# Attention ahead of two feed-forward stages: turned rows loaded two tiles ahead, output weight among the tiles, row split and logit-weight products at its end

## What was changed

- The turned rows of a tile are issued two tiles ahead of its `kv` rows in the load queue, where they stood directly ahead of them.
- The turned output weight is loaded in 8 pieces beside the tiles of chunks 1 to 4, with another layout in memory, where three loads stood behind all tiles.
- In a tile TensorE does the state read before the update, and the bonus product and its turning come after the tile's matmuls; ScalarE takes the last tile's `y` first, and stores it one tile after instead of two; VectorE scales `kst` one tile ahead.
- The logit-weight products come after the last tile, into another bank; their turning and their split are in the first step of the feed-forward block.
- The split of the first group's rows and a first Tanh are at the end of the attention block, and the warm-up matmuls at the seam are gone.

```diff
...
@@ -127,11 +128,19 @@
                 eng.dma_start(xg_sb, x_dram[g].rearrange("(a p) t -> p a t", p=P)).then_inc(xg_loaded, 16)
 
 
+            xT_h = sbf("xT_h", [P, 2 * KD * B * P], F32R)
+            xT_l = sbf("xT_l", [P, 2 * KD * B * P], F32R)
+            xT_h_made = ff_mem.enter_context(nc.semaphore("xT_h_made"))
+            xT_l_made = ff_mem.enter_context(nc.semaphore("xT_l_made"))
+            wl_done = ff_mem.enter_context(nc.semaphore("wl_done"))
+            table_in = sbf("table_in", [P, 1])
             xt_sb = sbf("xt_sb", [P, B, PAIRS, P])
             xt_stored = [ff_mem.enter_context(nc.semaphore(f"xt_stored{i}")) for i in range(B)]
             attention(nc, krT, kv, w, u_cols, w_in, w_outT, emb, tau, x_dram, load_group, xt_sb, xt_stored,
-                      ident, consts, rtau, bank7, win_h, win_l, w_logit)
-            turn_gates = feed_forward(nc, x2_dram, xg_sb, load_group, xg_loaded, xt_sb, xt_stored, ident, consts, bank7, win, w_ex, w_out, w_logit,
+                      ident, consts, rtau, bank7, win_h, win_l, xg_sb, xg_loaded, xT_h, xT_l, xT_h_made, xT_l_made,
+                      wl_done, table_in)
+            turn_gates = feed_forward(nc, x2_dram, xg_sb, load_group, xg_loaded, xT_h, xT_l, xT_h_made, xT_l_made,
+                         wl_done, table_in, xt_sb, xt_stored, ident, consts, bank7, win, w_ex, w_out, w_logit,
                          sumsq, w12, w12_h, w12_l, rows_sb, get_row, put_row, expert_at, ends_at, gathered,
                          first_loaded)
         experts(nc, x2_dram, out, w_ex, w12_h, w12_l, ident, bank7, rows_sb, get_row, put_row, gate, expert_at, ends_at, gathered,
...
@@ -268,6 +272,17 @@
 
         win_h_flat = win_h.rearrange("p a f -> p (a f)")
         win_l_flat = win_l.rearrange("p a f -> p (a f)")
+        woT_flat = woT_sb[:, :, :].rearrange("p a f -> p (a f)")
+        WO_PIECES = 2 * (CH - 2)
+        WO_PIECE = KD * FF // WO_PIECES
+
+        def wo_piece(c, b):
+
+            return woT_flat[:, bass.ds((2 * (c - 1) + b) * WO_PIECE, WO_PIECE)]
+
+        def xT_part(x, a):
+
+            return x[:, a * B * P:(a + 1) * B * P]
 
 
         with nc.Block() as block:
@@ -278,32 +293,40 @@
                     for s in range(2):
                         sp.dma_start(decay[s * HI:s * HI + D, 0, :], w[s]).then_inc(decay_in, 16)
 
-                def load(c, last=False):
+                def load_turned(c, b):
+                    n = B * c + b
+
+                    wait(sp, scaled, n - B + 1)
+                    wait(sp, rk_made, n - B + 1)
+                    if is_first(c):
+                        sp.dma_start(krT_sb[0:ROWS, b, :, :, :], krT[c, b]).then_inc(loadedT[b], 16)
+                    else:
+                        for s in range(2):
+                            rows = slice(s * HI, s * HI + D)
+                            sp.dma_start(krT_sb[rows, b, :, :, :], krT[c, b, rows, :]).then_inc(loadedT[b], 16)
+
+                def load(c, last):
                     for b in range(B):
                         n = B * c + b
-
-                        wait(sp, scaled, n - B + 1)
-                        wait(sp, rk_made, n - B + 1)
-                        if isinstance(c, int):
-                            sp.dma_start(krT_sb[0:ROWS, b, :, :, :], krT[c, b]).then_inc(loadedT[b], 16)
-                        else:
-                            for s in range(2):
-                                rows = slice(s * HI, s * HI + D)
-                                sp.dma_start(krT_sb[rows, b, :, :, :], krT[c, b, rows, :]).then_inc(loadedT[b], 16)
-                        if isinstance(c, int) and b == 0:
-                            sp.dma_start(u_sb[0:ROWS, :, :], u_cols).then_inc(u_in, 16)
-                            sp.dma_start(emb_sb[:, :], emb).then_inc(emb_in, 16)
-                            sp.dma_start(rtau[:, 0:1], tau.to_broadcast([P, 1])).then_inc(tau_in, 16)
 
                         wait(sp, summed, n - B + 1)
                         sp.dma_start(kv_sb[:, b, :, :], kv[c, b]).then_inc(loaded[b], 16)
                         if b >= 2:
                             wait(sp, low_made, 2 * c + b - 3)
                             sp.dma_start(raw[:, b - 2, :], w_in[c, b - 2]).then_inc(raw_loaded[b - 2], 16)
-
-                over(sp, CH, load)
-                for a in range(KD):
-                    sp.dma_start(woT_sb[:, a, :], w_outT[a]).then_inc(wo_loaded, 16)
+                        elif not is_first(c) and not last:
+                            sp.dma_start(wo_piece(c, b), w_outT[(c - 1), b]).then_inc(wo_loaded, 16)
+                        if b + 2 < B:
+                            load_turned(c, b + 2)
+                        elif not last:
+                            load_turned(c + 1, b + 2 - B)
+
+                load_turned(0, 0)
+                sp.dma_start(u_sb[0:ROWS, :, :], u_cols).then_inc(u_in, 16)
+                sp.dma_start(emb_sb[:, :], emb).then_inc(emb_in, 16)
+                sp.dma_start(rtau[:, 0:1], tau.to_broadcast([P, 1])).then_inc(tau_in, 16)
+                load_turned(0, 1)
+                chunks(sp, load)
 
                 for b in range(B):
                     sp.wait_ge(x_stored[b], 2 * 16 * 2)
@@ -397,10 +420,16 @@
                     for b in range(B):
                         n = B * c + b
 
+                        if b > 0:
+                            take(c, b - 1)
+                        elif not is_first(c):
+                            take(c - 1, B - 1)
                         act.wait_ge(bonus_turned, n + 1)
                         wait(act, bv_made, n - 1)
                         act.activation(bonus[:, b % 2, :, :], turned_ps.rearrange("p (q r) -> p q r", q=PAIRS)[:, :, 0:2],
                                        ACT.Copy).then_inc(bonus_taken, 1)
+                        if not last or b + 1 < B:
+                            keep_bonus(n + 1)
 
                         act.wait_ge(loaded[b], 16 * (c + 1))
                         act.wait_ge(bonus_taken, n + 1)
@@ -414,32 +443,22 @@
                                                          v_sb[:, b, head_at(q, r)], ACT.Copy,
                                                          scale=bonus[:, b % 2, q, r:r + 1])
                         last_bv.then_inc(bv_made, 1)
-                        if b > 1:
-                            store(c, b - 2)
-                        elif not isinstance(c, int) or last:
-                            store(c - 1, B + b - 2)
                         if b > 0:
-                            take(c, b - 1)
-                        elif not isinstance(c, int) or last:
-                            take(c - 1, B - 1)
-                        if not last or b + 2 < B:
-                            keep_bonus(n + 2)
+                            store(c, b - 1)
+                        elif not is_first(c):
+                            store(c - 1, B - 1)
                         if b >= 2:
                             wait_apart(act, passed_act, (raw_loaded[b - 2], 16 * (c + 1)))
                             act.activation(piece_of(c, b - 2, win_h_flat), raw[:, b - 2, :], ACT.Copy).then_inc(high_made, 1)
 
                 keep_bonus(0)
-                keep_bonus(1)
                 chunks(act, chunk)
-                act.wait_ge(wl_done, 1)
-                act.activation(wlT[:, :], upd[:, :], ACT.Copy).then_inc(wl_taken, 1)
-                store(CH - 1, B - 2)
+                act.wait_ge(xg_loaded, 16)
+                for a in range(KD):
+                    act.activation(xT_part(xT_h, a), xg_sb[:, a, :], ACT.Copy).then_inc(xT_h_made, 1)
                 take(CH - 1, B - 1)
                 store(CH - 1, B - 1)
-                act.wait_ge(wl_turned, 1)
-                act.activation(w_logit[:, :, :].rearrange("p (j t) e -> p t j e", j=B),
-                               scores[0][0][:, :].rearrange("p (t j e) -> p t j e", t=B, j=B)[:, :, :, 0:E],
-                               ACT.Copy).then_inc(wl_placed, 1)
+                act.activation(table_in[:, :], ident[:, 0:1], ACT.Tanh)
 
             @block.vector
             def _(dve):
@@ -523,16 +542,15 @@
                             dve.wait_ge(scored, 2 * n + s + 1)
                             dve.tensor_tensor(am[:, b % 2, s, :], scores[b % 2][s][:, :], mask[:, :],
                                               ALU.mult).then_inc(masked, 1)
-                        if is_first(c) and b == 0:
-                            scale_t(0, 1)
                         if b + 2 < B:
                             scale(c, b + 2)
-                            if not last:
-                                scale_t(c, b + 2)
                         elif not last:
                             scale(c + 1, b + 2 - B)
-                            if not isinstance(c, int) or c + 1 < CH - 1:
-                                scale_t(c + 1, b + 2 - B)
+                        if not last:
+                            if b + 1 < B:
```

(128 more changed lines are left out.)

## What the kernel has to compute

```
B, H, S, D = 4, 8, 768, 48
# attention with a decaying state, for every t of S
state = zeros(B, H, D, D)
cur   = einsum('bhd,bhe->bhde', u * k_t, v_t)
y_t   = einsum('bhd,bhde->bhe', r_t, state + cur)
state = w * state + einsum('bhd,bhe->bhde', k_t, v_t)
x = y.transpose(0, 2, 1, 3).reshape(B * S, H * D)          # 3072 x 384
# first feed-forward
h = x @ w_in                                               # 384 x 2048
x = (h - tanh(h)) @ w_out                                  # 2048 x 384
# routed feed-forward, 8 experts, the best one taken
logits = normalised(x) @ normalised(expert_emb).T / tau
out = gate * (relu(x @ w1[e]) @ w2[e])                     # 384 x 1024 x 384
```

## Where the time went without the edit

| what | value |
|---|---|
| median of 3 runs | 877.85 us (877.67 to 878.06) |
| profiled execution, its own time | 879.36 us |
| span of the profile | 877.6 us |
| PE busy | 845.4 us (96%) |
| DVE busy | 560.9 us (64%) |
| ACT busy | 482.7 us (55%) |
| POOL busy | 279.6 us (32%) |
| DMA | 180.00 MB, mean 205 GB/s |

### Profiler output for the unedited kernel

How to read it: one execution, slowest core, us unless ns; L and a number is a source line. 1 busy time by engine, 2 the same in 40 slices (tenths; PEclk the granted TensorE clock), 3 DMA queues, 4 the chain that set the end, 5 groups by cost and what they waited for, 6 DMA issues and landing times. The chain is left out here.

```text
span 877.6 us, 19154 instructions
## 1 busy us (share of the span) xinstructions
PE 845.4 (96%) x5584; PEld 744.3 (85%) x5585; DVE 560.9 (64%) x888; ACT 482.7 (55%) x1072; POOL 279.6 (32%) x319
## 2 busy tenths in 40 slices
PE   6999989999999999999999999999999999999995
PEld 5777757888998999899899899889899889989984
DVE  6788927999999999999999997711211211121120
ACT  3666746666877876876876866233332333333231
POOL 4445521222443343443334322122222232222211
PEclk8999999999999999999999999999999999999998
DMA  7898973114777867867877796498876566601100
GB/s 201 233 247 218 258 256 106 46 50 146 261 229 245 295 224 237 310 219 241 300 233 231 253 315 236 127 332 323 319 271 219 207 247 212 233 33 46 43 2 1
DMA packets 97881, 180.00 MB, mean 205 GB/s; under 512 B 9627, under 2 KB 24109, under 8 KB 97456
## 3 DMA queue, kind: packets, MB, share of 16 engines
q1 hardware_dynamic: 83888, 163.94, 56.9%
q0 software_dynamic: 3968, 10.82, 3.6%
q10 hardware_dynamic: 9984, 4.72, 2.2%
HBM read 114.96 MB, written 65.86 MB: 206 GB/s over the span
## 5 line engine op out<-in xcount | busy, mean ns | idle before, releaser
L1107 POOL TENSOR_TENSOR ew_l<-ew_raw,ew_h 128x512 fp32r<-128x512 f32 x96 | 126.6, 1325 | 215.2 <-DVE poly L1309 210.8
L1024 PE MATMUL y_ps<-wout_h,g_h 128*128 128x392 f32 x384 | 132.0, 344 | 4.0 <-ACT x_sb L1217 3.6
L1025 PE MATMUL y_ps<-wout_l,g_h 128*128 128x392 f32 x384 | 130.6, 340 | 0.0
L1026 PE MATMUL y_ps<-wout_h,g_l 128*128 128x392 f32 x384 | 130.4, 340 | 0.0
L1462 DVE TENSOR_TENSOR ex_hT_l<-e_bank,ex_hT_h 128x512 fp32r<-128x512 f32 x62 | 40.0, 686 | 125.1 <-ACT ex_hT_h L1618 125.1
L1024 PE MATMUL h_ps<-xT_h,win 128*128 (+1 forms) x288 | 113.7, 395 | 1.7 <-DVE diff L1290 1.6
L1025 PE MATMUL h_ps<-xT_l,win 128*128 (+1 forms) x288 | 113.4, 394 | 0.0
L1026 PE MATMUL h_ps<-xT_h,win 128*128 (+1 forms) x288 | 112.9, 392 | 0.0
L1197 ACT ACTIVATE g_h<-poly 128x512 fp32r<-128x512 f32 x96 | 61.1, 636 | 86.5 <-DVE poly L1309 86.0
L1618 ACT ACTIVATE ex_hT_h<-e_bank 128x512 fp32r<-128x512 f32 x62 | 33.8, 598 | 120.0 <-PE e_bank L1532 116.0
L1497 POOL DMA_INDIRECT out_dram<-ex_o_sb,put_i x31 | 31.0, 1001 | 204.3 <-ACT ex_o_sb L1602 204.3
(11 more groups left out here) (186 smaller groups left out, 1836.3 us busy)
## 6 DMA issues: line engine op xcount, KB each, us to landing
ew_raw<-in_w SPq DMA_DIRECT2D x96, 256.0 KB, 3.2
w_h<-ew_h SPq DMA_DIRECT2D x96, 256.0 KB, 3.5
w_l<-ew_l SPq DMA_DIRECT2D x96, 256.0 KB, 2.7
w_ex<-w_h SPq DMA_DIRECT2D x14, 1536.0 KB
w_ex<-w_l SPq DMA_DIRECT2D x14, 1536.0 KB
kv_sb<-in_kv SPq DMA_DIRECT2D x24, 384.0 KB, 4.4
krT_sb<-in_krT SPq DMA_DIRECT2D x40, 192.0 KB, 4.2
x_dram<-xt_sb ACTq DMA_DIRECT2D x48, 96.0 KB, 3.2
```

Source lines behind the costliest of these rows:

```text
L1024: pe.matmul(out, lh, rh, start=start, stop=False)
L1025: pe.matmul(out, lh, rl, start=False, stop=False)
L1026: return pe.matmul(out, ll, rh, start=False, stop=stop)
L1107: pool.tensor_tensor(ew_l[:, slot, :], raw, ew_h[:, slot, :].bitcast(F32), ALU.subtract).then_inc(ew_l_made, 1)
```

## Measured

New time over old: 0.9891, so faster.

The changed kernel takes 869.21 us (median of 5 runs, 865.36 to 870.02) against 877.85 us before, a ratio of 0.9891 with a 95% interval of 0.9859 to 0.9923. The profiled execution took 869.91 us, its span is 868.1 us.

What follows compares the result with a forecast made beforehand. The prediction took TensorE to bound the attention tiles nearly alone, loads close behind, and a serial chain to follow at the first feed-forward step. It summed 877.85 - 6.7 (end and seam) - 2.0 (tiles) = 869.2 us, range 863.5 to 874.5.

Steps and rivals of the forecast that it cites:

- TensorE bounds the tiles nearly alone, with the loads close behind: Attention tiles, 60 to 120 us: TensorE busy 28.73 of 30 us from 60 to 90, DMA share 0.85, then 0.95.
- The tiles' term, 2.0 us net: Inside the attention tiles: 5 us gained from shorter waits for multiplied rows, less 3 us charged for the output weight.
- The waits of 7.0 us for the multiplied rows: TensorE's four waits before the bonus product; earlier rows and a later bonus product should take most, say 5 us.
- The 3 us charged for the output weight among the tiles: 3 MB sharing busy DMA queues, worth 11 to 13 us of transfer, mostly in gaps; 3 us charged against the tiles.
- The end of attention and the seam, 6.7 us: Last tile to VectorE's first subtraction: 5.5 us to the first feed-forward matmul, 1.5 us more, less 0.3 us logit split.
- just starts earlier: Feed-forward stage behind attention: it only starts earlier, so the gains of 6.7 and 2.0 us come off the whole time.
- The sum, 8.7 us: Whole kernel: 6.7 us from end and seam and 2.0 us from the tiles, taken off 877.85 us to give 869.2.
- The slower way, tiles bound by DMA that take all 11 us of the added transfer: Attention tiles: the added transfer outweighs the gain at the end and gives 880 us; chance of slower overall 0.07.

## Review

### Why the prediction was right in its sum and wrong in its parts

The main cause of the measured gain is the start of attention: the changed load order and the changed order inside a tile, together or either alone, bring the first tile's sum some 2 us forward and let the loads run on behind it. With these two alone the kernel took 868.63 us where the kernel before took 876.41 on the same chip (ratio 0.9909), and the whole change took 867.09 there (0.9894). With both undone and everything else new it took 875.65 us, a ratio of 0.9970 to its own kernel before.

What the traces show of the chain is this. TensorE had the bonus products of tiles two and three ahead of the first tile's own matmuls, each waiting for that tile's multiplied rows (2.32 and 1.59 us), so the first sum came at 20.81 us. The load of the fifth tile's `kv` waits for that sum, and the loads behind it in the list waited with it: 11.6 us in the kernel before. The DMA engines ran half empty from 20 to 25 us (share 0.55). Loading turned rows two tiles ahead shortens the waits for them and puts them in front of the held `kv` load; doing the tile's matmuls first takes them out from behind the second of those waits. With only the products reordered the first sum was at 18.69 us, the DMA share from 20 to 25 us 0.93 and the fifth tile at 34.76 us; with only the loads reordered 18.55, 1.04 and 35.91 us; with neither 20.40, 0.48 and 39.84 us. Either one is enough, so undoing one costs nothing that can be measured.

How much of this is the half-empty stretch itself is not shown. TensorE was busy throughout from 20 to 30 us in the kernel before. It was the fourth tile that came late (35.33 us against 29.77), because the product for the sixth tile stood ahead of it and waited 1.87 us for GpSimd; and GpSimd had first waited 4.79 us for ScalarE's part of the split of `w_in`, with the sixth tile's rows already there at the end. In the profile with both orders as before and the rest new it waited 0.29 us for these rows as well. So the late first sum and the order of the lists count beside the held loads.

The start is the largest part of the gain, not all of it. The kernel with the tiles alone is 3.7 us ahead of the kernel before at the fifth tile and 8.3 at the 23rd (4.7 and 6.4 us against the profile of that kernel with more warm-up matmuls in the routing); the shorter undisturbed tile gives 0.14 us each time behind the start.

Point by point:

- TensorE bounds the tiles nearly alone, with the loads close behind. This was read from 60 us on, where it holds: the undisturbed tile takes 4.38 us in the kernel before (sums at 77.63, 82.00 and 86.38 us) and 4.24 us in the changed one (63.19, 67.43, 71.67), and the shorter one comes from the new order of TensorE's products: with the loads two tiles ahead but the old order it stayed at 4.38 us. It missed the first 35 us, where loads, GpSimd and TensorE hold each other, and there the time was to be had. This is the step that failed.
- The tiles' term, 2.0 us net. Measured with the tiles alone: 7.8 us (876.41 to 868.63). The waits of 7.0 us for the multiplied rows fell to 0.9 us, somewhat more than the 5 us forecast, but they are not the gain: other waits came in their place (2.5 us for the scaled rows, 2.3 us ahead of `y` products), so that up to 110 us TensorE's waits fell from 10.1 to 8.4 us only. The rest is clock (13.6 us at half before the last tiles against 6.8) and the shorter tile, and the tiles' term had neither.
- The 3 us charged for the output weight among the tiles was about right. The 23rd sum was at 113.27 us with the weight among the tiles and at 111.52 in the kernel with the tiles alone. With the weight put back behind all tiles the last score product came 3.4 us earlier, and 0.8 us was lost up to the first subtraction instead of won, since the first group's rows queued behind the weight.
- The end of attention and the seam, 6.7 us. In the two profiles the stretch from the 23rd tile's sum to VectorE's first subtraction of the feed-forward stage shrank by 7.2 us, and the mechanism was read rightly: no wait for the weight (2.79 us), products in 2.78 us instead of 4.48 at full clock, no warm-up matmuls. Its size is partly clock: this seam had 6.8 us at half clock in the profile of the kernel before; in two others with the old seam it had 3.4, and the stretch took 17.8 and 16.9 us instead of 19.3. In time little of it came through. With only these parts new the kernel won 0.3% (interval 0 to 0.6%) with the weight among the tiles and nothing (ratio 0.9997) with it behind them; on top of the tiles it gave 1.5 us (868.63 to 867.09), within the intervals. The claim that the feed-forward stage "just starts earlier" failed here: the stretch from the first subtraction to the end of the span did not keep its length. In all eleven profiles it took 738.5 to 740.4 us where the routing between feed-forward and experts had 3.4 or 6.8 us at half clock, and 742.7 to 743.5 where it had 10.2 or 13.6. With only the end and seam new, TensorE's half-clock time over the run did not fall (30.8 us against 29.2), though its profile had none left at the seam; in that profile the routing stage had 13.6 us of it.
- The sum, 8.7 us, matched the measured 8.64 us by luck: the tiles were put too low by 5.8 us and the end too high by about 5, and the two errors cancelled.
- The slower way, tiles bound by DMA that take all 11 us of the added transfer, did not come. Its 880 us do not follow from the forecast's own terms either: 869.2 us with 11 instead of 3 us charged give 877.2.

Much of the gain is clock. The half-clock time of the runs (the time at TensorE's lower clock level, from the mean granted clock) was 27.7 us before, 19.7 with the tiles alone and 19.0 with the whole change. As an estimate, a microsecond at half clock costs at most half of one, so of the 9.3 us up to 4.4 are clock and the rest is waits and the shorter tile. A line fitted through the times of all timed runs of the experiments and of the changed kernel, with a level for each kernel, gives an estimate of 0.42 us for each microsecond at half clock. At equal half-clock time its levels put the kernel with only the end and seam new 2.0 to 3.0 us below the kernel before, the one with the tiles alone 4.3 and the whole change 5.9, each good to about 1 us. So the end and the seam are worth something, but less than half of the 6.7 us forecast.

The Trainium skill, in "TensorE: Matmul & The Clock Gate", section "HAM oscillation — how this bites in real kernels", says that waits for data between groups of matmuls drop the array to its lower clock, so that the next group starts cold. The trace agrees in kind, with a wait shorter than those of the page's example: the clock fell during the wait of 1.87 us, and from 30 to 35 us the kernel before ran at a clock of 0.68. In both profiles of the changed kernel the clock is 1.00 from 25 us to the end of attention; with more warm-up matmuls in the routing, and the same attention, it had 6.8 us at half from 50 us on. At the very start, from 15 to 20 us, both kernels run near half clock (0.50 and 0.57), so that the clock is not what sets the first tile apart.

What stays open is why the routing stage is at half clock for 3.4 us in one execution and 10.2 or 13.6 us in another. More warm-up matmuls ahead of the place where TensorE idled 0.72 us in the first profile of the changed kernel moved the time of neither kernel (ratios 0.9902 and 1.0007), and the clock fell all the same. Yet the eleven profiles fall in two groups: in the four with an idle there (0.72 or 0.73 us in three, 0.29 in one) the clock was low for 10.2 or 13.6 us, in the seven without it for 3.4 or 6.8. In those seven it had fallen before or during the warm-up matmuls, which then ran longer and covered the idle (4.11 us for 20 of them against 3.20), so it is not shown which brings which. It is also not shown that the seam's gain is lost there in every run; only single profiles show it.

### What to carry to other kernels

Read the first few tiles by themselves: a load that waits for the first result holds every load behind it in the same queue, and 11.6 us of that stood in the queue's own waits and as a DMA share of 0.55 in one 5 us window, while TensorE's waits there looked small and spoke of other engines. Two changes that cure the same delay do not add, so undo them one at a time and together. A seam that gets shorter in a trace need not shorten the run by as much; time it alone before counting it.

### What the runs showed of the hardware that was not expected

The same kernel with the same instructions had its clock at half for 10.2 us of the routing stage in one profile and for 3.4 us in another, with first subtractions 0.04 us apart, and spans of 868.1 and 864.0 us. In the longer one TensorE idled 0.72 us before the clock fell, and was busy 8.83 of the 10 us from 550 to 560 us, at a mean clock of 0.59. In the shorter one it did not idle at that place.
